# Attention, a dense SoLU layer and a top-1 expert layer on one core: two expert slots placed behind the dense tiles, ranks in three batches, order and gates as records

## The diff under test

The table of slots gets a fixed beginning. The expert with the most rows among the first eight tiles (the star) is chosen while the dense tiles run, its weights are loaded and split beside the last tiles, and its first two slots, filled from the first 14 tiles, run right behind the dense tiles, in code of their own, before the tables exist. The ranks are counted in three batches (tiles 0 to 7, 8 to 13, 14 to 17), the first two between the tiles. Each row's number and gate are scattered as one record of 8 bytes to the row's place in DRAM by an indirect DMA per tile on GpSimd; a slot's order and gates are then one load of 128 records. The one-hot matrices by slot, the matmuls that read them and the fillers are gone. The logits of tiles 16 and 17 are computed on TensorE, from transposed rows. The rows of the first 14 tiles are stored a second time, in a table of their own, from which the first two slots gather. The core of the diff:

```diff
--- before.py
+++ after.py
+STAR_TILES, MORE_TILES, ROWED = 8, 14, 16
+BATCHES = [(0, STAR_TILES), (STAR_TILES, MORE_TILES), (MORE_TILES, TILES)]
+AHEAD, LEAST = 2, 3
+REGION = N + 3 * P
+RECORDS = P + E * REGION
...
+            def load_records(s, row, semaphore):
+                sp.dma_start(perm[:, s, :], rec_dram[bass.ds(row, P), :]).then_inc(semaphore, 16)
...
+            with sp.Fori(0, MORE_TILES // 2) as m:
                 for u in range(2):
                     store_rows(m * 2 + u, u)
-            store_rows(TILES - 2, 0)
-            sp.wait_ge(s_rv, FIRST)
+            sp.wait_ge(s_rv, STAR)
             expert = sp.value_load(star_i[0:1, 0:1], min_val=0, max_val=E - 1)
             load_pairs(expert, 1, range(4))
+            store_rows(MORE_TILES, 0)
+            sp.wait_ge(s_rec[0], 16 * STAR_TILES)
+            load_records(0, expert * REGION + P, ld_rec[0])
+            store_rows(MORE_TILES + 1, 1)
+            store_rows(MORE_TILES + 2, 0)
+            load_pairs(expert, 1, range(4, 6))
+            sp.wait_ge(s_rec[1], 16 * (MORE_TILES - STAR_TILES))
+            load_records(1, expert * REGION + 2 * P, ld_rec[1])
+            load_pairs(expert, 1, range(6, SPLITS))
             store_rows(TILES - 1, 1)
-            load_pairs(expert, 1, range(4, SPLITS))
             sp.wait_ge(s_rv, TABLES)
+            sp.wait_ge(s_rec[2], 16 * (TILES - MORE_TILES))
+            for s in range(AHEAD, SCOLS):
+                load_records(s, entry(sp, "row0", s, 0, RECORDS - P), ld_rec[min(s, 4)])
...
+            def scatter_records(batch, tiles):
+                for t in tiles:
+                    pool.indirect_dma_start(rec_dram, bass.IndirectOffsetOnAxis(ap=dest[:, t:t + 1], axis=0), rec[:, t, :], None,
+                                            bounds_check=RECORDS - 1, oob_is_err=False).then_inc(s_rec[batch], 16)
...
+            def rows_of(s, rows):
+                early = type(s) is int and s < AHEAD
+                pool.indirect_dma_start(xg, None, ahead_dram if early else x2_dram, bass.IndirectOffsetOnAxis(ap=rows, axis=0),
+                                        bounds_check=MORE_TILES * P - 1 if early else N, oob_is_err=False).then_inc(g_done, 16)
...
+            pool.wait_ge(s_fill, 16)
+            pool.wait_ge(s_rv, GATED[0])
+            scatter_records(0, range(4))
+            centre(14, 0)
+            norm(12)
+            scatter_records(0, range(4, STAR_TILES))
+            centre(15, 1)
+            norm(13)
+            centre(16, 0)
+            norm(14)
             for u in range(2):
...
+                pool.wait_ge(st_ahead[u], 16 * MORE_TILES // 2 + 16)
+            pool.wait_ge(ld_rec[0], 16)
+            rows_of(0, ahead_rows(0))
+            centre(17, 1)
+            norm(15)
+            pool.wait_ge(s_rv, GATED[1])
+            scatter_records(1, range(*BATCHES[1]))
+            norm(16)
+            norm(17)
+            pool.wait_ge(ld_rec[1], 16)
+            pool.wait_ge(xt_ready, 1)
+            rows_of(1, ahead_rows(1))
+            pool.wait_ge(s_rv, GATED[2])
+            scatter_records(2, range(*BATCHES[2]))
...
+            def x2T_out(t):
+                act.wait_ge(x2t_ready, t - ROWED + 1)
+                nc.scalar.activation(x2T[:].rearrange("p k j -> p (k j)"), TR[:, 0, :], ACT.Copy).then_inc(x2t_out, 1)
...
+            rows_out(15, 1)
+            gate_exps(1)
+            act.wait_ge(st_lo, TILES)
+            split_hi(0, star_set, (0,))
+            t_hi_out(16)
+            chain(17, 1, lambda: split_hi(0, star_set, (1, 2)))
+            rows_out(16, 0)
+            x2T_out(16)
+            t_hi_out(17)
+            act.wait_ge(xt_ready, 1)
+            nc.scalar.activation(x_hi[:].rearrange("p k j -> p (k j)"), XTP0, ACT.Copy).then_inc(xt_hi, 1)
+            split_hi(0, star_set, (3, 4))
+            rows_out(17, 1)
...
+            split_hi(0, star_set, (5,))
+            relu(0, 0)
+            x2T_out(17)
+            split_hi(0, star_set, (6,))
+            ht_hi_out(0, 0)
+            relu(0, 1)
+            split_hi(0, star_set, (7,))
+            gate_exps(2)
+            ht_hi_out(0, 1)
+            xt_hi_out(1)
+            relu(1, 0)
+            ht_hi_out(1, 0)
+            relu(1, 1)
+            ht_hi_out(1, 1)
+            xt_hi_out(2)
...
+            def best_of(batch):
+
+                a, b = BATCHES[batch]
+                n = b - a
+                step(V.tensor_reduce(rs[:, 3, a:b], logits[:, a:b, :], AX.X, ALU.max))
+                step(V.tensor_tensor(by_tile(0, batch), logits[:, a:b, :], over_last(rs[:, 3, a:b], E), ALU.subtract))
+                step(V.scalar_tensor_tensor(by_tile(4, batch), by_tile(0, batch), 0.0, over_mid(iota_e[:], n),
+                                            ALU.is_equal, ALU.mult))
+                step(V.tensor_reduce(rs[:, 4, a:b], by_tile(4, batch), AX.X, ALU.min))
+                step(V.tensor_tensor(onehot[:, E * a:E * b].rearrange("p (e t) -> p e t", t=n), over_mid(rs[:, 4, a:b], E),
+                                     over_last(iota_e[:], n), ALU.is_equal))
+                assert steps[0] == ONEHOT[batch], steps
+
+            def rank(batch, since):
+
+                a, b = BATCHES[batch]
+                n, off = E * (b - a), LG_COUNTS[batch]
+                dve.wait_ge(s_cnt, batch + 1)
+                in_tile, whole = LG[:, off:off + n], LG[:, off + n:off + 2 * n]
+                first = whole.rearrange("p (e t) -> p e t", e=E)[:, :, 0]
+                step(V.tensor_tensor(first, first, since, ALU.add))
+                step(V.tensor_tensor_scan(cols(2, batch), carry[batch][:].rearrange("p e t -> p (e t)"), whole, 0.0,
+                                          ALU.mult, ALU.add))
+                step(V.tensor_tensor(cols(3, batch), cols(2, batch), in_tile, ALU.add))
+                step(V.tensor_tensor(cols(4, batch), cols(3, batch), onehot[:, E * a:E * b], ALU.mult))
+                step(V.tensor_reduce(rs[:, 7, a:b], by_expert(4, batch).rearrange("p e t -> p t e"), AX.X, ALU.add))
+                step(V.tensor_copy(dest[:, a:b], rs[:, 7, a:b]))
+                assert steps[0] == DEST[batch], steps
+
+            def shifted(batch):
+
+                a, b = BATCHES[batch]
+                dve.wait_ge(s_npow, b)
+                step(V.tensor_scalar(rs[:, 1, a:b], rs[:, 0, a:b], 1e-6, None, ALU.add))
+                step(V.reciprocal(rs[:, 2, a:b], rs[:, 1, a:b]))
+                step(V.tensor_tensor(by_tile(5, batch), by_tile(0, batch), over_last(rs[:, 2, a:b], E), ALU.mult))
+                assert steps[0] == SHIFTED[batch], steps
+
+            def gates(batch):
+
+                a, b = BATCHES[batch]
+                dve.wait_ge(s_rexp, batch + 1)
+                step(V.tensor_reduce(rs[:, 5, a:b], by_tile(1, batch), AX.X, ALU.add))
+                step(V.tensor_scalar(rs[:, 6, a:b], rs[:, 5, a:b], 1e-9, None, ALU.add))
+                step(V.reciprocal(rec[:, a:b, 1], rs[:, 6, a:b]))
+                assert steps[0] == GATED[batch], steps
+
+            def choose_star():
+
+                step(V.tensor_tensor(count, last_of(0), base0, ALU.subtract))
+                step(V.tensor_reduce(most, count, AX.X, ALU.max))
+                step(V.scalar_tensor_tensor(ranks, count, most, iota_e[:], ALU.is_equal, ALU.mult))
+                step(V.tensor_reduce(star_e, ranks, AX.X, ALU.min))
+                step(V.tensor_scalar(star_i[:], star_e, float(E), None, ALU.add))
+                assert steps[0] == STAR, steps
...
+            def logits_out(t):
+                dve.wait_ge(lg_ready, t - ROWED + 1)
+                step(V.tensor_copy(logits[:, t, :], LG[:, E * (t - ROWED):E * (t - ROWED) + E]))
...
+            def tables():
+
+                step(V.tensor_tensor(count, last_of(2), base0, ALU.subtract))
+                step(V.tensor_tensor(size, count, least, ALU.max))
+                step(V.tensor_scalar(tmp_i[:, 0, :], size, float(P - 1), None, ALU.add))
+                step(V.tensor_scalar(tmp_i[:, 1, :], tmp_i[:, 0, :], 7, None, ALU.arith_shift_right))
+                step(V.tensor_copy(n_sl, tmp_i[:, 1, :]))
+                step(V.tensor_tensor(before[:, 1], before[:, 0], over_mid(n_sl, E), ALU.mult))
...
+                step(V.tensor_reduce(tabf[:, COL["row0"]:COL["row0"] + SCOLS], rows, AX.X, ALU.add), lag=1)
...
+                step(V.tensor_copy(tab[:], tabf[:]))
+                for name, n, mask in (("spar", SLOTS, 1), ("expert", E, E - 1)):
+                    field = tab[:, COL[name]:COL[name] + n]
+                    step(V.tensor_scalar(field, field, mask, None, ALU.bitwise_and), lag=1 if n > E else 0)
...
+            dense_body(9, 1, between=lambda: best_of(0))
+            dense_body(10, 0, between=lambda: rank(0, base0))
+            dense_body(11, 1, between=lambda: shifted(0))
+
+            def star_chosen():
+                gates(0)
+                choose_star()
+
+            dense_body(12, 0, between=star_chosen)
```

(255 more changed lines are left out.)

459 lines of the change are left out of this document (148 added, 311 removed).

## What the kernel has to compute

```python
# attention: batch 4, heads 8, seq 576, head_dim 64; softmax over blocks of 64 up to the row's own
x = attn_out.transpose(0, 2, 1, 3).reshape(2304, 512)
h = x @ w_in                                   # 512 x 1024
e = np.exp(h - h.max(-1, keepdims=True))
solu = h * e / (e.sum(-1, keepdims=True) + 1e-09)
ln = (solu - mean) / np.sqrt(var + 1e-06) * g_ln
x = ln @ w_out                                 # 1024 x 512
xn = x / (norm(x) + 1e-06);  en = expert_emb / (norm(expert_emb) + 1e-06)
logits = xn @ en.T / tau
expert_idx = logits.argmax(1)
gate_w = softmax(logits)[arange(N), expert_idx]
for e in range(8):                             # w1[e] 512 x 1024, w2[e] 1024 x 512
    mask = expert_idx == e
    out[mask] = gate_w[mask, None] * (np.maximum(x[mask] @ w1[e], 0.0) @ w2[e])
```

## Baseline

| | before |
|---|---|
| time, median of 3 runs | 726.57 us |
| the profiled execution: its own time, its span | 728.12 us, 726.4 us |
| TensorE busy (matmuls) | 659.6 us, 91% of the span |
| VectorE busy | 473.6 us, 65% |
| ScalarE busy | 323.8 us, 45% |
| GpSimd busy | 217.0 us, 30% |
| expert weights, loads of 512 KB: count, median from issue to landing | 40, 4.2 us |
| rows gathered by indirect DMA: count, median from issue to landing | 22, 3.5 us |

### Profiler output for the unedited kernel

The page is one execution under the profiler, slowest core; times in us unless marked ns, Lnnn a source line. Parts: engine busy times, 40 slices in busy tenths (PEclk is TensorE's granted clock), DMA queues, the critical chain, the costliest instruction groups (busy, mean ns, idle before and its releaser), DMA issues.

```text
span 726.4 us, 14994 instructions
## 1 busy us (share of the span) xinstructions
PE 659.6 (91%) x4256; PEld 533.6 (73%) x4258; DVE 473.6 (65%) x1089; ACT 323.8 (45%) x694; POOL 217.0 (30%) x297
## 2 busy tenths in 40 slices
PE   2999999999699999999999714999999998999994
PEld 2888888887478888888888602788787876777873
DVE  5798989886247989898989999732222267353221
ACT  2677777776044444444444222532121256352211
POOL 3667666664011222222223244111111111111111
PEclk9999999999999999999999866899999999999998
DMA  6233433331300000000000052741111147441110
GB/s 160 73 101 118 126 112 99 105 96 34 115 1 30 29 14 29 14 29 14 29 14 29 15 188 74 257 161 43 43 42 33 41 157 262 151 142 45 44 45 23
DMA packets 26798, 57.01 MB, mean 78 GB/s; under 512 B 4865, under 2 KB 5889, under 8 KB 26642
## 3 DMA queue, kind: packets, MB, share of 16 engines
q1 hardware_dynamic: 23410, 46.19, 19.9%
q0 software_dynamic: 3360, 10.49, 4.3%
HBM read 47.21 MB, written 9.98 MB: 79 GB/s over the span
## 4 chain that ended last, share of the span: by engine, by line
PE 81%; DVE 8%; DMA 4%; issue 3%; ACT 2%; ACTq 1%; SPq 0%; POOL 0%; DVEq 0%; POOLq 0%
PE H L1258 14%; PE OE L1368 13%; PE HE L1368 12%; PE OUT L1268 12%; PE ring L1172 7%; PE O L1187 7%; PE S L1161 6%; DVE dot L887 3%; DMA raw<-in_w 3%; PE S L1154 2%; PE HTP L1345 2%; PE TR L1291 2%; ACT wx L673 1%; DMA emb_b<-emb_unit_rows 1%; PE XTP L1339 1%
## 5 line engine op out<-in xcount | busy, mean ns | idle before, releaser
L887 DVE SCALAR_TENSOR_TENSOR dot<-x,emb_b 128x512 bf16<-128x512 f32 x144 | 108.4, 806 | 0.0
L1368 PE MATMUL HE<-wx,x_hi 128*128 x320 | 105.9, 413 | 0.9 <-DVE wx L1040 0.6
L1368 PE MATMUL OE<-wx,t_hi 128*128 x320 | 103.4, 404 | 2.2 <-DVE t_lo L1095 2.2
L481 POOL TENSOR_SCALAR prob<-prob,rinv 128x512 f32<-128x512 f32 (+2 forms) x144 | 84.5, 607 | 60.9 <-DVE rinv L781 60.9
L1268 PE MATMUL OUT<-wx,t_hi 128*128 128x512 f32 x288 | 91.3, 399 | 2.6 <-DVE t_lo L878 2.6
L570 ACT ACTIVATE prob<-S,nmax 128x512 f32<-128x512 f32 (+2 forms) x144 | 77.8, 561 | 33.4 <-DVE nmax L773 33.4
L1258 PE MATMUL H<-wx,x_hi 128*128 128x512 f32 x288 | 83.1, 411 | 7.3 <-DVE x_lo L848 7.3
L773 DVE TENSOR_REDUCE nmax<-S 128x1 f32<-128x512 f32 (+2 forms) x144 | 65.8, 510 | 12.8 <-PE S L1164 11.7
L683 ACT ACTIVATE scr<-HE 128x512 f32<-128x512 f32 x40 | 23.9, 597 | 112.3 <-PE HE L1368 111.4
L1095 DVE TENSOR_TENSOR t_lo<-HTP,t_hi 128x512 fp32r<-128x512 f32 x40 | 27.6, 691 | 70.9 <-ACT t_hi L688 70.9
L1368 PEld LDWEIGHTS HE<-wx,x_hi 128*128 128x128 f32 x320 | 58.9, 193 | 19.0 <-issue 8.2
(11 more groups left out here) (202 smaller groups left out, 1186.5 us busy)
## 6 DMA issues: line engine op xcount, KB each, us to landing
raw<-in_w SPq DMA_DIRECT2D x40, 512.0 KB, 4.2
k_raw<-in_kT SPq DMA_DIRECT2D x16, 288.0 KB, 3.2
x_rows<-x SPq DMA_DIRECT2D x18, 256.0 KB, 2.0
vm<-in_v_main SPq DMA_DIRECT2D x16, 256.0 KB, 2.6
wraw<-in_w_moe SPq DMA_DIRECT2D x16, 256.0 KB, 3.1
q_raw<-in_qT SPq DMA_DIRECT2D x16, 144.0 KB, 3.0
q_raw<-in_qT SPq DMA_DIRECT2D x16, 128.0 KB, 2.8
emb_b<-emb_unit_rows SPq DMA_DIRECT2D x1, 2048.0 KB, 7.2
```

Source lines behind the costliest of these rows:

```text
L481: nc.gpsimd.tensor_scalar(p, p, rinv[:, r:r + 1], 1.0, ALU.mult, ALU.mult).then_inc(norm_done, 1)
L887: last = nc.vector.scalar_tensor_tensor(dot[:, e, :], x2[:, u, :], 1.0, emb_b[:, e, :], ALU.mult, ALU.mult, accum_out=logits[:, bass.ds(t, ...
L1368: mm = T.matmul(to, x[:, k, :], wx[:, bass.ds(par, 1), part, chunk, :].rearrange("p o n -> p (o n)"), start=(first and n == 0), stop=(last ...
```

## Timing with the edit

New time over old: 1.0069, so slower.

| | before | after |
|---|---|---|
| time, median | 726.57 us (5 runs) | 731.86 us (5 runs, 730.91 to 733.88) |
| span of the profiled execution | 726.4 us | 729.9 us |
| ReLU of the first, second, third, fourth slot begins | 460.18, 474.56, 486.71, 499.38 us | 425.00, 445.75, 485.75, 501.03 us |
| last slot's ReLU begins | 707.33 us | 708.50 us |

The ratio of the times is 1.0069, with a 95% interval of 1.0052 to 1.0087: the change makes the kernel slower, by 0.7%. One run of the kernel before, at 776.39 us, was a disturbed one and is not in the ratio.

A forecast was written before the change was run, and what follows sets the result against it. VectorE's routing was taken to bound the stretch behind the dense tiles. Tables near 441 us, 26 records some 16 us, weights split near 463, third ReLU about 465 against 486.71: 22 us gained, 705 us forecast, range 692 to 719.

The forecast's parts named there:

- the step from the tables to the third slot: After the tables (441 us), 26 record loads precede the next weights, split near 463 us; third slot's ReLU at about 465 us.
- the hole and the queue: Behind the dense tiles TensorE idles 14.55 us; two slots (25.3 us) fit there, then record loads on SyncE set the gain.
- the size of a record load: On SyncE, ahead of the next expert's weights: about 0.6 us per table read, so 26 records take some 16 us.
- when the tables are complete: VectorE's routing behind the dense tiles: tables complete near 441 us, ten earlier, without 9.25 us of dot products and slot one-hots.
- the later slots keep their pace: Slots after the third: they keep their pace, so the 22 us gained at the third slot's ReLU remain.
- the strongest way to slower: Routing steps stretch dense tiles, a record load costs twice as much: third ReLU near 495 us, 735 us; slower 0.06.

## Looking back

### Why the prediction was wrong

It forecast 705 us, a gain of 3%; measured were 731.86 us, a loss of 0.7%. Of the step from the tables to the third slot it had the path right and the main cost wrong, and it put the tables too early.

**Main cause.** SyncE issues 26 record loads one after the other, 1.12 us each and 28.4 us together, and only then the next expert's weights. ScalarE's program splits these weights ahead of the third slot's ReLU, so it waits 26.66 us for them, and TensorE stands still for 22.25 us in the middle of that slot. The ReLU of the first slot came 35.2 us earlier than before, that of the third only 1.0 us earlier. With the addresses of the loads as constants, so that they took 12.3 us, TensorE stood still for 6.26 us and the kernel took 715.22 us; with 20 loads in place of 26 it took 725.04 us. Each load is worth its issue time, nearly one for one. The third slot does not use these weights: by this input's routing the first ten slots are the star's. Only the order of ScalarE's program makes the ReLU wait for them; no run moved the split behind the ReLU.

**Right: the hole and the queue.** That TensorE would work in the stretch behind the dense tiles, that two slots could leave the stretch behind it, and that the record loads ahead of the weights would then set the third slot's ReLU, by way of ScalarE's order, was so: TensorE began the third slot at 459.73 us, 23.9 us earlier than before, where 25.3 us were forecast for two slots.

**Wrong: the size of a record load.** The prediction took 0.6 us for each: of the 5.98 us between the tables and the first split of weights before, it gave 4.2 us to the landing and shared the rest among three table reads. That prices the read alone; the issue of a load was counted as nothing. Measured were 1.12 us with the read and 0.48 us without it, so a read is 0.64 us here. 26 loads took 28.4 us where 16 were forecast: 12.4 us of the miss. That 0.6 came so near to 0.64 is partly luck. SyncE's timeline before shows when those weights were asked for:

```profile
453.96 4.34 SPq L412 DMA_DIRECT2D raw<-in_w  x4
```

This is 2.49 us after the tables, 0.83 us for each of three reads with what lies about them, and the split followed after 3.49 us and not 4.2.

**Wrong: when the tables are complete.** Forecast 441 us, measured 449.64 us, only 1.83 us earlier than before. The steps of the tables take 6.3 us, but VectorE does them behind the scaling of the first slot's result, which begins at 442.71 us, and that came late. Tile 17's products end at 422.2 us where about 418 was forecast. Then the first slot was slow: its ReLU and the second's are 20.75 us apart, where undisturbed slots take 12.6. In that slot TensorE waits 3.02 us for an operand that ScalarE makes only behind its split of the star's last weights: these are loaded after a record load that waits for the scatter of the second batch, which lands at 424.9 us (421.47 + 3.47), so that ScalarE splits them from 430.06 us on. It waits another 1.60 us for VectorE's low part of the last of these weights, which stands behind the ranks and gates of the third batch in VectorE's program. The prediction had no such path through scatter, record load and weights; the trace shows it, and no run altered it. With the 12.4 us of the record loads these 8.6 us make 21.0 us, against the 20.75 us by which the forecast third ReLU (465 us, measured 485.75) was missed.

**Wrong: the later slots keep their pace.** The third ReLU is 1.0 us earlier than before, the fourth 1.7 us later: 2.6 us are lost between them, and from there on the pace holds (the last is 1.2 us later). TensorE was busy for 14.61 of the 15.28 us between the two. While it stood still its granted clock fell to 0.50 of full speed, the lower of its two levels (1.2 GHz), and with matmuls running again from 486.38 us it was back at 1.00 only at 491 us; undisturbed slots take 12.6 us at 1.00.

**Half right: the dense tiles.** As the strongest way to slower the prediction named dense tiles stretched by the routing steps, together with a record load at twice its price, and put the time at 735 us, outside its range. Both came about: a load cost 1.12 us, and from the rows of tile 0 to those of tile 16 passed 197.4 us where 190.2 us had passed before. That routing steps are what stretched the tiles is argued from where the loss falls, not shown by a run. It does not show at tile 16, because the wait for the table of embeddings had left the head of the stage and tile 0 came 7.4 us earlier, which the prediction did not foresee. With that wait put back the kernel took 738.48 us. That 735 us is so near to the measured time is partly luck: the third ReLU came at 485.75 us and not near 495, and more was lost behind it.

**What stays open.** The order of the queue alone is no cure. With four of the weight loads ahead of 24 of the record loads the third ReLU came at 467.90 us, but VectorE then waited 11.35 us for all records before it served the third slot's second product, and the kernel took 725.23 us. And from the issue of the last scatter to the end of the span pass 9.96 us (729.9 minus 719.94) where 7.69 us passed before (726.4 minus 718.71); it is 9.9 us in the four altered kernels too, so it comes with the change and not with its queue. No run shows what it is; it is some 2.3 us of the loss. The two profiles are 3.5 us apart and the medians 5.3 us, mostly because the profiled execution of the kernel before took 728.12 us and its median is 726.57 us.

### What to carry to other kernels

Count the queue of the engine that issues the transfers as an engine's work: here each load whose address comes from a table cost the read and the issue, 1.12 us together, and what stood behind 26 of them was late by their sum, though each moves only 1 KB. When work is moved into a hole, look at what the next work waits for, at which queue it shares with the newcomer, and whether it needs what it waits for: here the load that mattered brought weights for a slot eight further on. And a semaphore shared by a row of loads, awaited for the whole row, makes the first user pay for the last load (11.35 us in the run with weights loaded first).

### What the runs showed of the hardware

A load of 1 KB, 8 bytes for each of 128 partitions, lands 1.7 us after its issue (median), but on SyncE one with a table read follows the other only after 1.12 us, and one with a constant address after 0.48 us. The price of many small loads was in issuing them, with their table reads, and not in moving the bytes: 26 of them move 26 KB in 28.4 us. The Trainium skill, "DMA: Bandwidth & Descriptors", section "Issuing engines are not separate DMA queues", says that what several issuing engines save is the sequencer's time, usually small relative to the DMA. For one load this case's trace agrees: its issue takes 0.34 us of SyncE, and it lands after 1.7 us. For a row of them the issues add up, to 28.4 us with the table reads, while the landings overlap: with the weights loaded first, VectorE's wait for all 24 loads ended 1.6 us after the last issue (484.11 against 482.48 us).

The same page, section "Why a DMA increments its semaphore by 16 and not by 1", says that only the full count shows that all data has landed, and that a semaphore shared by transfers in flight shows nothing in between; it advises one for each slot in flight. The kernel keeps to the first half, as it waits for the full sum of the loads that share a semaphore. The wait of 11.35 us before the row list of slot 4 is what that cost with the weights loaded first: that slot's own record was the first of the 24 loads, issued at 456.27 us. No run gave each slot a semaphore of its own.
